# Two sets of raw small weights, one set of split first-layer weights, and the last scatter behind the loop

### What does this kernel compute?

```python
def _moe_ref(x, w_gate, w_output_gate, w1, w2):
    N, D, E, F = (2304, 512, 8, 1024)
    logits = x @ w_gate
    e_idx = np.argmax(logits, axis=1)
    ...
    for e in range(E):
        mask = e_idx == e
        h = np.maximum(x[mask] @ w1[e], 0.0)
        ye = h @ w2[e]
        out[mask] = gate_w[mask, None] * eom[mask, e, None] * ye
```

### Which lines change?

The second sets w_hi1 and w_lo1 go, and w_small gets a second set; small experts 1, 5 use one, 3, 7 the other. The first-layer split of expert e+1 now always runs in the first tile of small expert e (before: expert 2's in tile 2 of the opening, 4's in expert 1, 6's in expert 5). GpSimd gathers ahead of the wait for the result, and not behind the scatter. The last tile's result goes to a buffer of its own (x_last), written by ScalarE and VectorE, and is scattered behind the loop. In small tiles each column group takes 256 columns in a row in place of four-part runs of 32 columns taken from each 128; the second layer's load and the transposes follow.

```diff
-            def load_small(e, layer):
+            def load_small(e):
+                u = e // 2 % 2
                 x = expert_at(e)
-                if layer == 0:
-                    wait(sp, small_read, e // 2)
-                    sp.dma_start(w_small[0][:, :, :], w1[x, :, :].rearrange("(n r) f -> r n f", r=P)).then_inc(ld_small[0], 16)
-                else:
-
-                    wait(sp, small_free, e // 2)
-                    sp.dma_start(w_small[1][:, :, :], w2[x, :, :].rearrange("(c r) d -> r c d", r=P)).then_inc(ld_small[1], 16)
+                sp.dma_start(w_small[u][0][:, :, :], w1[x, :, :].rearrange("(n r) f -> r n f", r=P)).then_inc(ld_small[u][0], 16)
+
+                sp.dma_start(w_small[u][1][:, :, :], w2[x, :, :].rearrange("(r c) d -> r c d", c=KF)).then_inc(ld_small[u][1], 16)
...
             sp.wait_ge(slots_done, 2)
-            load_small(1, 0)
-            load_small(1, 1)
+            load_small(1)
+            load_small(3)
             load_layer(4, 0)
-            load_small(3, 0)
-            load_small(3, 1)
             load_layer(4, 1)
+            sp.wait_ge(small_free, 1)
+            load_small(5)
             load_layer(6, 0)
-            load_small(5, 0)
-            load_small(5, 1)
             load_layer(6, 1)
-            load_small(7, 0)
-            load_small(7, 1)
+            sp.wait_ge(small_free, 2)
+            load_small(7)
...
                 ahead = t - 2 + XR
-                if t > 1:
+                if t > 1 and ahead < ES:
                     pool.wait_ge(stored[t % 2], 16 * (t // 2))
+                    gather(ahead, gathered)
                 pool.wait_ge(y_done, t + 2)
                 nc.gpsimd.indirect_dma_start(
...
                 if t > 1 and ahead < ES:
-                    if t > 2:
-                        pool.wait_ge(gathered, 16 * (ahead - EARLY_TILES - 2))
-                        pool.sem_inc(x_ready, 1)
-                    gather(ahead, gathered)
+                    pool.wait_ge(gathered, 16 * (ahead - EARLY_TILES - 1))
+                    pool.sem_inc(x_ready, 1)
...
-                for t in range(N // P, ET):
-                    more.enter_context(pool.If(total > t))
+                for t in range(N // P, ET - 1):
+                    more.enter_context(pool.If(total > t + 1))
                     scatter(t)
 
+            pool.wait_ge(last_slots, 1)
+            pool.wait_ge(last_done, 2)
+            nc.gpsimd.indirect_dma_start(
+                out=out[:, :], out_offset=bass.IndirectOffsetOnAxis(ap=slot_last[0:QT, :], axis=0),
+                in_=x_last[:, :], in_offset=None, bounds_check=N - 1, oob_is_err=False).then_inc(last_stored, 16)
             for u in range(2):
                 pool.wait_ge(stored[u], landed[u])
-            pool.wait_ge(gathered, all_gathered)
+            pool.wait_ge(last_stored, 16)
...
-                    if isinstance(t, int):
-                        act.wait_ge(slots_done, 2)
-                        for k in range(KD):
-                            high(2, k)
...
-                    ahead = lambda *ks: [high({1: 4, 5: 6}[e], k) for k in ks] if first and e in (1, 5) else None
+                    ahead = lambda *ks: [high(e + 1, k) for k in ks] if first and e < E - 1 else None
...
-            small_result(ring(total - 1), LAST_RESULT)
+            for q in range(2):
+                part = slice(q * QT, (q + 1) * QT)
+                last = nc.scalar.activation(x_last[:, q * P:(q + 1) * P], LAST_RESULT[part, 0:P], ACT.Copy,
+                                            scale=x_ring[part, ring(total - 1), DM:DM + 1])
+            last.then_inc(last_done, 1)
...
-                        for k in range(KD):
-                            low(2, k)
...
-                    ahead = lambda *ks: [low({1: 4, 5: 6}[e], k) for k in ks] if first and e in (1, 5) else None
+                    ahead = lambda *ks: [low(e + 1, k) for k in ks] if first and e < E - 1 else None
...
-                        V.transpose(hid_small[:, 4 * f:4 * f + 4, :].rearrange("r c s -> r (c s)"), hid[:, f * P:(f + 1) * P]).then_inc(hidT_lo[f], 1)
+                        V.transpose(hid_small[:, 4 * f:4 * f + 4, :], hid[:, 0:256].rearrange("r (n b) -> r b n", b=KF)[:, 4 * f:4 * f + 4, :]).then_inc(hidT_lo[f], 1)
...
-            expert_tiles(dve, expert)
+            total = expert_tiles(dve, expert)
+
+            V.tensor_copy(slot_last[:, :], slot_tok_i[:, bass.ds(total - 1, 1)]).then_inc(last_slots, 1)
+            dve.wait_ge(y_mm, total)
+            for q in range(2, 4):
+                part = slice(q * QT, (q + 1) * QT)
+                last = V.tensor_scalar(x_last[:, q * P:(q + 1) * P], LAST_RESULT[part, 0:P],
+                                       x_ring[part, ring(total - 1), DM:DM + 1], None, ALU.mult)
+            last.then_inc(last_done, 1)
...
-                        last = mm(S3[q * QT:(q + 1) * QT, 0:256], x_small[:, c, :], quarter(w_small[0][:, c, :], q), c == 0, c == KD - 1)
+                        last = mm(S3[q * QT:(q + 1) * QT, 0:256], x_small[:, c, :], w_small[e // 2 % 2][0][:, c, q * 256:(q + 1) * 256], c == 0, c == KD - 1)
```

More of the change, by code:

```diff
@@ L127, in memory_attention_top1_moe @@
     first_i = sb("first_i", [P, E + 1], i32)
-    last_f = sb("last_f", [P, 3])
-    last_i = sb("last_i", [P, 3], i32)
+    last_f = sb("last_f", [P, 2])
+    last_i = sb("last_i", [P, 2], i32)
+    slot_last = sb("slot_last", [P, 1], i32)
     r_in_early = sb("r_in_early", [P, LAST * TPB, EARLY_TILES, 2], bf16)
@@ L214, in memory_attention_top1_moe @@
     x_cur = sb("x_cur", [P, DM])
-    w_small = [sb("w_small0", [P, KD, 1024]), sb("w_small1", [P, KF, DM])]
-    w_hi1, w_lo1 = [sb(name, [P, KD, 1024], f32r) for name in ("w_hi1", "w_lo1")]
+    w_small = [[sb(f"w_small{u}0", [P, KD, 1024]), sb(f"w_small{u}1", [P, KF, DM])] for u in range(2)]
     def weights(e, k, lo=False):
         hi_lo = w_lo0 if lo else w_hi0
-        if k < KD and e // 2 % 2 == 1:
-            return (w_lo1 if lo else w_hi1)[:, k, :]
         return hi_lo[k // KD][:, k % KD, :]
     x_small = sb("x_small", [P, KD, QT])
+    x_last = sb("x_last", [QT, DM])
     hid_small = sb("hid_small", [P, KF, QT])
@@ L311, in memory_attention_top1_moe @@
     ld_w = [sem(f"ld_w{n}") for n in range(PC)]
-    ld_small = [sem(f"ld_small{n}") for n in range(2)]
-    small_read = sem("small_read")
+    ld_small = [[sem(f"ld_small{u}{n}") for n in range(2)] for u in range(2)]
     small_free = sem("small_free")
@@ L339, in memory_attention_top1_moe @@
     last_known = sem("last_known")
+    last_slots = sem("last_slots")
+    last_done = sem("last_done")
+    last_stored = sem("last_stored")
     def valid(g):
@@ L735, in _ @@
             landed = [pool.value_load(last_i[0:1, u:u + 1], min_val=16, max_val=16 * ET) for u in range(2)]
-            all_gathered = pool.value_load(last_i[0:1, 2:3], min_val=16, max_val=16 * ET)
             def scatter(t):
                 ahead = t - 2 + XR
-                if t > 1:
+                if t > 1 and ahead < ES:
                     pool.wait_ge(stored[t % 2], 16 * (t // 2))
+                    gather(ahead, gathered)
                 pool.wait_ge(y_done, t + 2)
@@ L1281, in last_counts @@
                 total = first_f[:, 2 * E:2 * E + 1]
-                link(V.tensor_scalar(last_f[:, 0:1], total, 0.5, -0.25, ALU.mult, ALU.add))
+                link(V.tensor_scalar(last_f[:, 0:1], total, 0.5, -0.75, ALU.mult, ALU.add))
                 link(V.tensor_scalar(last_f[:, 1:2], last_f[:, 0:1], ROUND, -ROUND, ALU.add, ALU.add))
-                link(V.tensor_tensor(last_f[:, 0:1], total, last_f[:, 1:2], ALU.subtract))
-                link(V.tensor_scalar(last_f[:, 2:3], total, float(ES - XR + 2), float(XR - EARLY_TILES - 4), ALU.min, ALU.add))
+                link(V.scalar_tensor_tensor(last_f[:, 0:1], total, -1.0, last_f[:, 1:2], ALU.add, ALU.subtract))
                 V.tensor_scalar(last_i[:, :], last_f[:, :], 16.0, None, ALU.mult).then_inc(last_known, 1)
@@ L1837, in first_layer @@
                             pe.wait_ge(xT_hi, t)
-                            T.matmul(dst, x_hi[:, c, :], weights(e, c)[:, cols], start=True, stop=False).then_inc(small_read, 1)
+                            T.matmul(dst, x_hi[:, c, :], weights(e, c)[:, cols], start=True, stop=False)
                             T.matmul(dst, x_hi[:, c, :], weights(e, c, True)[:, cols], start=False, stop=False)
@@ L1861, in second_layer @@
                         last.then_inc(y_mm, 1)
-            def quarter(w, q):
-                return w.rearrange("r (c q n) -> r q c n", q=4, n=QT)[:, q, :, :]
             def small_first_layer(t, e, first):
                 if first:
-                    pe.wait_ge(ld_small[0], 16 * (e // 2 + 1))
+                    pe.wait_ge(ld_small[e // 2 % 2][0], 16 * (e // 4 + 1))
                 for s in (relu_act, relu_dve):
@@ L1881, in small_second_layer @@
                     if c == 0:
```

(4 more changed lines are left out.)

### What does the profiler show before the change?

How to read it: one execution, slowest core, us unless ns; L and a number is a source line. 1 busy time by engine, 2 the same in 40 slices (tenths; PEclk the granted TensorE clock), 3 DMA queues, 4 the chain that set the end, 5 groups by cost and what they waited for, 6 DMA issues and landing times.

```text
span 452.4 us, 13072 instructions
## 1 busy us (share of the span) xinstructions
PE 437.4 (97%) x4849; PEld 335.5 (74%) x4849; DVE 290.5 (64%) x849; ACT 255.2 (56%) x619; POOL 205.1 (45%) x200
## 2 busy tenths in 40 slices
PE   8999999999999999999999999999999999999992
PEld 6677777777677677788888877678887788887762
DVE  5889898999999998876722268472227622222461
ACT  5888998899999886322422257272227522222253
POOL 7566776769889974316211122321113211111344
PEclk9999999999999999999999999999999999999998
DMA  7234444467633833333790016999312730000100
GB/s 238 82 107 114 137 134 122 126 201 262 207 108 112 291 71 90 110 134 85 254 395 31 24 49 225 351 407 368 133 47 72 271 141 22 25 29 29 37 12 19
DMA packets 45143, 64.14 MB, mean 142 GB/s; under 512 B 7454, under 2 KB 26398, under 8 KB 45088
## 3 DMA queue, kind: packets, MB, share of 16 engines
q1 hardware_dynamic: 40288, 53.81, 35.5%
q0 software_dynamic: 4800, 9.60, 6.4%
HBM read 57.86 MB, written 11.94 MB: 154 GB/s over the span
## 4 chain that ended last, share of the span: by engine, by line
PE 92%; DMA 3%; issue 2%; DVE 1%; POOL 1%; ACT 0%; ACTq 0%; POOLq 0%; SPq 0%; DVEq 0%
PE S L1599 30%; PE S L1780 15%; PE S L1781 14%; PE S L1782 14%; PE STK L1599 4%; PE TP_ps L1599 4%; PE TP_ps L1595 3%; DMA w_small<-in_moe_w 2%; PE STK L1811 2%; PE STK L1595 2%; PE TP_ps L1824 2%; PE S L1595 1%; DMA x_ring<-x_tokens,slot_tok_i 1%; DVE probs L1043 1%; POOL x_ring L660 0%
## 5 line engine op out<-in xcount | busy, mean ns | idle before, releaser
L744 POOL DMA_INDIRECT out<-x_ring,slot_tok_i x27 | 28.6, 1058 | 167.8 <-ACT x_ring L894 120.8
L802 ACT ACTIVATE probs<-probs,neg_max 128x128 f32<-128x128 f32 (+2 forms) x144 | 82.9, 582 | 5.9 <-DVE neg_max L1043 5.1
L1599 PE MATMUL S<-k_pair,q_pair 64*128 64x256 f32 (+5 forms) x384 | 65.2, 445 | 0.0
L1043 DVE CUSTOM_DVE_ANT_0 probs<-S,mask 128x128 f32<-128x128 f32 (+3 forms) x128 | 55.1, 486 | 6.6 <-PE S L1599 6.1
L1780 PE MATMUL S<-w_hi0b,hid_hi 128*128 128x512 f32 x144 | 59.0, 410 | 0.3 <-ACT x_ring L882 0.3
L902 ACT ACTIVATE x_hi<-STK 128x512 fp32r<-128x512 f32 x25 | 15.0, 598 | 78.1 <-PE STK L1811 62.3
L1781 PE MATMUL S<-w_lo0b,hid_hi 128*128 128x512 f32 x144 | 56.3, 391 | 0.0
L1782 PE MATMUL S<-w_hi0b,hid_lo 128*128 128x512 f32 x144 | 56.1, 390 | 0.0
L660 POOL DMA_INDIRECT x_ring<-x_tokens,slot_tok_i x33 | 39.9, 1209 | 31.7 <-DMA x_tokens<-r_scale 10.1
L1780 PE MATMUL S<-w_hi,x_hi 128*128 128x512 f32 x137 | 53.8, 393 | 0.0
L1782 PE MATMUL S<-w_hi,x_lo 128*128 128x512 f32 x137 | 53.4, 389 | 0.0
(11 more groups left out here) (254 smaller groups left out, 902.4 us busy)
## 6 DMA issues: line engine op xcount, KB each, us to landing
w_small<-in_moe_w SPq DMA_DIRECT2D x8, 2048.0 KB, 9.8
w_raw<-in_moe_w SPq DMA_DIRECT2D x28, 512.0 KB, 10.7
q_pair<-in_qt SPq DMA_DIRECT2D x15, 288.0 KB, 2.9
k_pair<-in_kt SPq DMA_DIRECT2D x15, 288.0 KB, 3.5
v_nat<-in_v SPq DMA_DIRECT2D x16, 256.0 KB, 3.5
x_tokens<-x_out SPq DMA_DIRECT2D x16, 256.0 KB, 2.3
x_ring<-in_moe_w SPq DMA_DIRECT2D x2, 512.0 KB, 5.1
m_aug<-in_m_aug SPq DMA_DIRECT2D x1, 648.0 KB, 5.9
```

The lines of the kernel that those rows point to most:

```text
L744: nc.gpsimd.indirect_dma_start(out=out[:, :], out_offset=bass.IndirectOffsetOnAxis(ap=slot_tok_i[:, t:t + 1], axis=0), in_=x_ring[:, t % X ...
L802: last = nc.scalar.activation(pr, pr, ACT.Exp, bias=neg_max[:, slot, h:h + 1], scale=-1.0, accum_out=sums[g % 2][:, at, 0:1])
L1043: last = V.tensor_tensor_reduce(row(slot, h * width, (h + 1) * width), rows, hide, -SCALE, 3.0e38, ALU.add, ALU.min, neg_max[:, slot, h:h ...
L1599: mm = lambda dst, lhs, rhs, start, stop: T.matmul(dst, lhs, rhs, start=start, stop=stop, skip_group_check=True)
```

### What were the times without the change?

| | us |
|---|---|
| Time before, median of 3 (454.0 to 454.13) | 454.06 |
| The profiled execution's own time | 454.09 |
| Its span | 452.4 |
| TensorE busy in it | 437.4 (97%) |
| VectorE busy | 290.5 (64%) |
| ScalarE busy | 255.2 (56%) |
| GpSimd busy | 205.1 (45%) |

### What was expected?

The prediction took the kernel as bound by TensorE in the expert loop and a serial tail behind it. Its sum was 454.06 - 3.0 - 0.9 + 0.3, about 450.4 us, with a range of 448.8 to 451.9 us.

### Did it help?

The kernel needs nearly the same time, 0.4% less.

| | before | after |
|---|---|---|
| Time, median of 5 runs, us | 454.00 | 451.78 |
| Range, us | 453.09 to 454.13 | 451.57 to 452.64 |
| The profiled execution's own time, us | 454.09 | 452.64 |
| Its span, us | 452.4 | 450.9 |
| TensorE busy, us | 437.4 | 437.1 |

The ratio of the times is 0.996 with a 95% interval of 0.9943 to 0.9977: faster by about 1.8 us (1.0 to 2.6). The ratio takes in all executions; the two medians alone are 2.2 us apart. The forecast was 3.66 us less. The profiled execution after the change was the slowest of its five. The end of the last matmul is that of the timeline's last row of TensorE: 440.76 + 3.11, and 439.65 + 3.22.

The account below looks back on a forecast made before the run.

Parts of the forecast that it names:

- The tail's term: Serial tail behind the expert loop: both unused gathers go, last scatter begins near 446.3 us, span ends 3.0 us sooner.
- The waits for w_small: TensorE in the expert stage: a second set of raw small weights removes all 0.9 us of waiting.
- The two new places of the split: First-layer splits of experts 2 and 4, in the small tile just ahead of each: 0.3 us added for both together.
- Strided transposes and columns in a row: Small tiles: transposes lie beside TensorE's work, column order changes no count of matmuls; both zero.
- TensorE's part: Expert loop: 0.9 us less from w_small waits, 0.3 us more from the new splits; 0.6 us less forecast.

### Why was the prediction right in direction and wrong in size?

The main cause of the outcome: the change took two gathers, about 3 us, out of GpSimd's tail, and so laid bare a jump over code that is never run, 2.98 us. GpSimd scatters its tiles in a long chain of nested branches; this input has 27 tiles, and on the way out of the chain it jumps over 55 bodies. Before the change that jump ran beside the last gather, with about 0.4 us of it standing out; after it, the last scatter has to wait for it. From the last matmul to the end it was 8.5 us before and 8.0 after. With the chain cut so that 4 bodies are jumped over and not 55, it was 5.7 us, and the kernel took 449.3 us. That run was 4.4 us below the kernel before, where the change as made is 1.8 us below it.

- The tail's term was the step that failed: the last scatter was to take the place of a gather and begin near 446.3 us, with 3.06 us behind it, so that 3.0 us go. It began at 448.21 us, 5.3 us behind the last matmul; the last gather before had begun nearly as far behind it, 5.5 us, at 449.34. The tail gave 0.5 us and not 3.0, and about 0.3 us of that it also gave with the old tail kept (8.3 us). The work was taken off as forecast, but the sum looked only at instructions that a timeline shows. Between the last scatter in the loop and the one behind it stands the branch out of the chain, and a branch isn't counted as busy time. In the trace before, the same jump lay in the 3.06 us behind the start of the last gather, which the forecast carried over as that gather's landing alone: its branch ran at 449.1 us and the next recorded instruction of GpSimd at 451.9, with a packet of instructions between. The trace of the kernel before shows this, among the instructions of GpSimd's sequencer.
- That what is missing of the forecast lies in this jump is shown three ways: the gap between the chain's branch and the next instruction is 2.98 us with 55 bodies jumped over and 0.14 us with 4; with the other 51 placed behind the last scatter the time stays at 449.4 us; and the kernel before with the short chain gained only 1.1 us (interval 2.2 to none). With short chains on both sides the change is worth 3.3 us, close to the forecast 3.66; of it the tail gives 2.2 us. Against the kernel before as it was, with its long chain, the tail with the short chain is 2.8 us shorter (8.5 to 5.7), near the 3.0 of the forecast.
- What happens in the jump is inferred. One packet of instructions moves in the gap of the kernel after, 1.3 us behind the branch and 1.6 us before the next instruction; what fills those 1.6 us isn't shown. Where 4 bodies are jumped over no packet shows in the tail, and where 28 are jumped over one shows only when the gap of 0.44 us is over. The Trainium skill, "Runtime: NRT & Kernel Launch", section "Instruction fetch mechanics", says that a taken branch whose target isn't in the current window of two pages forces a fetch of the target page before execution can go on. The runs agree in kind: 28 bodies took 0.44 us, with no packet in the gap, and 55 bodies 2.98 us, with one. Where between them the cost sets in wasn't tried.
- The waits for w_small, 0.9 us, were to go. They went by name, and TensorE's idle time in the expert stage fell by 0.9 us. But one of the two, 0.46 us, stayed as a wait for x_small, the tokens of the tile that comes next: the matmul began 0.41 us behind the end of VectorE's copy of x_small before (280.21 to 280.62) and 0.40 us after (279.91 to 280.31), so that removing w_small's part of this wait gave nothing. The rest of the gain came from shorter waits elsewhere. With the sets and column order alone, the old tail kept, the kernel was 1.5 us (0.6 to 2.4) below that of before.
- The two new places of the split, ahead of experts 2 and 4, were to cost 0.3 us: no cost can be seen. Ahead of expert 2 TensorE is busy for all of the 36.8 us from 240 to 276.8 in both traces. Where expert 4's first layer opens, TensorE waited 0.24 us before and 0.26 us after. The last low part was done at 290.56 us and the first layer opened at 293.32. Expert 6, which the forecast took as its measure, had its last low part done 1.8 us behind the opening of its first layer (349.46 and 347.63 us); expert 4 had it done 2.8 us ahead.
- Strided transposes and columns in a row were to bring nothing: matmuls of the small tiles' first layer stayed at 379 ns. A transpose went from 0.31 to 0.42 us, and the last one held TensorE's weight load for 0.16 us. The last stretch of small matmuls took 3.22 us for 3.11.

TensorE's part so gave 0.9 us for 0.6 forecast, and the tail 0.5 for 3.0: 1.4 in all, which is the difference of the two profiled executions, 454.09 and 452.64 us. The medians of five are 2.2 us apart, and the 0.8 us between isn't resolved: executions of one kernel differ by as much.

### What carries over to other kernels?

Read the tail for what the timeline doesn't list: where an engine's last work is to come behind a loop or a chain of branches with a bound known only at run time, look which code is jumped over on the way out. Here the jump cost nothing behind the last store, beside its landing, and 0.14 us when it was short; a form that does either and still serves every number of tiles wasn't run. A span of time that ends a kernel behind its last instruction may hold two things at once; taking one of them away leaves the other. A wait that a profile names may also cover a second one that ended with it, so price its removal by the next releaser.

### What did the runs show of the hardware that was not expected?

A jump of GpSimd over 55 unrolled bodies took 2.98 us (at most 2.7 us in the kernel before, beside a gather), one over 28 bodies 0.44 us and one over 4 bodies 0.14 us, with no other wait in between. Executions of one kernel also differ in when the expert stage begins, by up to 3 us with nothing changed (first small tile at 262.4, 263.1 and 265.4 us with the same code ahead of it; in the last of these the granted clock of the first 50 us was 0.97, in the others 1.00), so the end of one trace alone says little of a change of 1 us; the lengths of stages agree far better (179.8 to 179.9 us from the first small tile to the last matmul in all five traces with two sets of small weights, 180.6 and 180.7 in the two with one set).
